# Attention, mixture of experts and a gated feed-forward on one core: the softmax inverse spread through DRAM, and seven products from the second weight piece on

## What was changed

- The softmax sums of a tile are turned by one transpose, inverted on VectorE as a row per head (`inv_t`), written to DRAM and read back broadcast over 64 partitions into `inv_col`, on the queue that also loads the second batch (now one part after each tile).
- `ones` is set first on GpSimd, and TensorE multiplies `ones` 11 times before and 5 times after the first scores.
- `w1_hi` and `w1_lo` no longer share memory with attention, and the first piece's up weights are rounded during the second batch of attention.
- The second batch's up group of piece 0 follows the turned logits at once; some sums of x are made ahead of the copies of the logits.
- Piece 1 is done by seven products.

```diff
-        PLAIN = (0, 1, MS, MS + 1)
+        PLAIN = (0, MS, MS + 1)
...
+                def spread_inverse(n):
+
+                    sp.wait_ge(s_inv, n * 2 + 2)
+                    sp.dma_start(inv_d[n % 2], inv_t[:, :]).then_inc(s_invw, 16)
+                    sp.wait_ge(s_invw, n * 16 + 16)
+                    sp.wait_ge(s_xdiv, 2 + n)
+                    for a in range(2):
+                        sp.dma_start(inv_col[a * D:(a + 1) * D, :, :],
+                                     inv_d[n % 2].rearrange("(x h a) q -> a x h q", a=2, x=1)[a]
+                                     .to_broadcast([D, HP, P])).then_inc(s_icol, 16)
...
-                        pool.wait_ge(s_inv, n * 2 + 2)
-                        pool.wait_ge(s_iturn, n + 1)
-                        pool.tensor_tensor(
-                            out=inv_row[:, :, :],
...
-                if isinstance(s, int) and s in (2, MS + 2):
+                if isinstance(s, int) and s in (1, MS + 2):
                     pool.wait_ge(s_mlo, 6 if s < MS else 12)
...
-                            if i >= 2 and h == 0:
-                                take_inverse(n - 2, inverse_bank(0))
-                            elif h == 0:
-                                with act.If(b):
-                                    take_inverse(QT + i - 2, inverse_bank(0))
+                                    round_up(0, 0, plain=True)
...
             take_outputs(0, 0, 1, range(3, TB))
+            weights(1, 1)
             for b in range(B):
-                relus(1, 1, b, plain=True)
                 round_last(b, 0)
-            weights(2, 2)
-            for s in range(2, PIECES):
+            for s in range(1, PIECES):
                 relus(s, s, 0)
                 relus(s, s, 1)
                 weights(s + 1, s + 1)
...
+            def invert_turned(n):
+
+                dve.wait_ge(s_iturn, n + 1)
+                if n:
+                    dve.wait_ge(s_invw, n * 16)
+                nc.vector.tensor_scalar(inv_t[:, :], bank[2][0:H, 0:P], EPS, None, ALU.add).then_inc(s_inv, 1)
+                dve.wait_ge(s_inv, n * 2 + 1)
+                nc.vector.reciprocal(inv_t[:, :], inv_t[:, :]).then_inc(s_inv, 1)
...
+            def to_first_piece():
+
+                mixes[0] = 0
+                difference(0, B12, B11)
+                less(0, B22, mix_x)
+                copy_logits(1)
+                mix_rest(0, 0, 0)
+                relu_rest(0, 0, 0, 0)
+                difference(0, B22, B12)
+                copy_logits(2)
+                relu_rest(0, 0, 0, 1)
+                relu_rest(0, 0, 0, 2)
...
                 up_plain(0, 0, 0, between=between)
-
+                up_plain(0, 0, 1, between=lambda n: pe.wait_ge(s_sink, 2) if n == 2 else None)
+
+            def busy(n):
+
+                for m in range(n):
+                    pe.matmul(bank[7][:, 0:P], ones[:, :], ones[:, :], start=True, stop=True)
+
+            pe.wait_ge(s_ones, 1)
+            busy(WARM)
...
+                    def turn_sums(i):
+
+                        pe.transpose(bank[2][0:H, 0:P], exp_sum[:, i % 2, :], ident[:, :]).then_inc(s_iturn, 1)
...
-            pe.wait_ge(s_sink, 2)
-            up_plain(0, 0, 1)
             down(0, 0, 0)
...
-                if s == 1:
-                    up_plain(s, s, 0)
-                else:
-                    up_seven(s, s, 0, mixed=0 if s == 2 else None)
+                up_seven(s, s, 0, mixed=0 if s == 1 else None)
```

More of the change, by code:

```diff
@@ L83, in attention_moe_ffn @@
         banded = sb(ctx, "banded", [P, 1], I32)
+        w1_hi = sb(ctx, "w1_hi", [P, 2, 7, 2, P], F32R)
+        w1_lo = sb(ctx, "w1_lo", [P, 2, 7, 2, P], F32R)
         att = ExitStack()
-        split_hi = sb(att, "split_hi", [P, PIECES, KT, 2 * P], F32R)
-        split_lo = sb(att, "split_lo", [P, PIECES, KT, 2 * P], F32R)
+        split_hi = sb(att, "split_hi", [P, 2, KT, 3 * P], F32R)
+        split_lo = sb(att, "split_lo", [P, 2, KT, 3 * P], F32R)
         q_sb = sb(att, "q_sb", [P, QT, HP, P])
@@ L97, in attention_moe_ffn @@
         x_row = sb(att, "x_row", [P, 2, HD])
-        inv_row = sb(att, "inv_row", [P, H, D])
-        inv_col = sb(att, "inv_col", [P, HD])
         neg_max = sb(att, "neg_max", [P, 2, H])
@@ L107, in attention_moe_ffn @@
         score = sb(band, "score", [P, H, 2, P])
+        inv_col = sb(band, "inv_col", [P, HP, P])
+        inv_t = sb(band, "inv_t", [H, P])
         probT = sb(band, "probT", [P, 2, 2, 2, P])
@@ L132, in attention_moe_ffn @@
         moe = ExitStack()
-        w1_hi = sb(moe, "w1_hi", [P, 2, 7, 2, P], F32R)
-        w1_lo = sb(moe, "w1_lo", [P, 2, 7, 2, P], F32R)
+        mixed_hi = sb(moe, "mixed_hi", [P, B, 3, 2, TH], F32R)
+        mixed_lo = sb(moe, "mixed_lo", [P, B, 3, 2, TH], F32R)
+        w_sum = sb(moe, "w_sum", [P, 3, 2, P])
+        kept = sb(moe, "kept", [P, B, 2, TH])
         w2_hi = sb(moe, "w2_hi", [P, 2, 2, HD], F32R)
         w2_lo = sb(moe, "w2_lo", [P, 2, 2, HD], F32R)
-        mixed_hi = sb(moe, "mixed_hi", [P, B, 3, 2, TH], F32R)
-        mixed_lo = sb(moe, "mixed_lo", [P, B, 3, 2, TH], F32R)
         hid_hi = sb(moe, "hid_hi", [P, B, 2, S], F32R)
@@ L141, in attention_moe_ffn @@
         acc = sb(moe, "acc", [P, TT, HD])
-        w_sum = sb(moe, "w_sum", [P, 3, 2, P])
         pair_sum = sb(moe, "pair_sum", [P, TH])
         spare = sb(moe, "spare", [P, 4, TH])
-        kept = sb(moe, "kept", [P, B, 2, TH])
         mix_x = w_sum[:, :, :, :].rearrange("p m k n -> p (m k n)").rearrange("p (k n) -> p k n", k=2)
@@ L181, in attention_moe_ffn @@
         s_xn = sem("s_xn")
-        s_irow = sem("s_irow")
+        s_invw = sem("s_invw")
         s_iturn = sem("s_iturn")
@@ L240, in combined @@
         def combined(s):
-            return 4 * (s - 1) if not isinstance(s, int) or s < MS else 4 * (s - 3)
+            return 4 * s if not isinstance(s, int) or s < MS else 4 * (s - 2)
         def score_keys(h):
@@ L265, in attention_moe_ffn @@
         DIRECT = 2
-        WARM = 12
+        WARM = 11
+        FILL = 5
         BY_ACT = 3
         def split_of(parts, i):
-            return parts[:, i % 2, :, 0:P], parts[:, 2 + i % 2, :, :]
+            return parts[:, i % 2, :, 0:P], parts[:, i % 2, :, P:3 * P]
         def raw_of(i):
@@ L278, in sums_bank @@
             return bank[6 + n % 2]
-        def inverse_bank(n):
-            return bank[1 if n == TT - 1 else 2]
+        inv_d = nc.dram_tensor("inv_d", (2, H, P), F32, kind="Internal").ap()
         def path(eng):
@@ L309, in _ @@
             with sp.If(banded_sp):
[L311 to L316, removed]
+                def spread_inverse(n):
[7 more added lines that the diff above has]
+                                     .to_broadcast([D, HP, P])).then_inc(s_icol, 16)
+                for n in range(TT):
+                    spread_inverse(n)
+                    for part, tiles in enumerate(LOADS):
+                        if tiles.stop == n:
+                            sp.wait_ge(s_pv, 2 + n * HP)
+                            load(1, part)
             with sp.Else():
@@ L384, in _ @@
                                 second_rows(QT + i - 2, i % 2)
-                        pool.wait_ge(s_inv, n * 2 + 2)
-                        pool.wait_ge(s_iturn, n + 1)
-                        pool.tensor_tensor(
-                            out=inv_row[:, :, :],
-                            in0=exp_inv[:, :].rearrange("p (h a) -> p h a", a=1).to_broadcast([P, H, D]),
-                            in1=ones[:, 0:D].rearrange("p (a d) -> p a d", a=1).to_broadcast([P, H, D]),
-                            op=ALU.mult).then_inc(s_irow, 1)
             def combine(s):
@@ L472, in take_last @@
                         .then_inc(s_pta, 1)
[L474 to L478, removed]
                 def first_rows(n, slot):
@@ L523, in _ @@
                                     first_rows(QT + i - 2, i % 2)
-                take_inverse(TT - 2, inverse_bank(TT - 2))
                 take_last(TT - 1, QT - 1)
@@ L528, in _ @@
                 act.wait_ge(s_sc, TT * HP)
-                round_up(0, 0, plain=True)
-                take_inverse(TT - 1, inverse_bank(TT - 1))
                 round_down(0, 0)
@@ L647, in scale_first @@
                         .then_inc(s_scl, 1)
-            weights(1, 1, plain=True)
+            round_mix(0, 0, 0)
             act.sem_inc(s_mcp, 3)
             relu_tile(0, 0, 0, 0, plain=True)
-            for n in range(3):
-                relu_tile(0, 0, 0, n + 1, plain=True)
-                round_mix(0, 0, n)
+            round_mix(0, 0, 1)
+            relu_tile(0, 0, 0, 1, plain=True)
+            relu_tile(0, 0, 0, 2, plain=True)
+            round_mix(0, 0, 2)
+            relu_tile(0, 0, 0, 3, plain=True)
             relus(0, 0, 1, plain=True)
@@ L736, in _ @@
         def _(dve):
-            for s, n in ((s_xdiv, 2), (s_icol, 2), (s_xrest, 2), (s_iturn, 1), (s_tt, 8), (s_tr, 4), (s_pt, 3), (s_pta, 1), (s_pv, 2), (s_xn, 1), (s_xt, 2),
```

(120 more changed lines are left out.)

## The program it belongs to

```python
# B=2, H=8, S=768, D=64; n_global=8, n_local=96
scores = q @ k.T / sqrt(D) + bias              # banded: 96 local keys and 8 global ones
a = exp(scores - max);  a = a / (sum(a) + 1e-9)
x = (a @ v) -> [1536, 512]

logits = x @ w_gate                            # [1536, 8]
P = exp(logits - logits.max())
for _ in range(8):                             # Sinkhorn rounds
    P /= P.sum(1) + 1e-9;  P /= P.sum(0) + 1e-9;  P *= N / E
out = sum_e P[:, e:e+1] * (relu(x @ w1[e]) @ w2[e])      # w1[e]: 512 x 1024

h = out @ w_in                                 # w_in: 512 x 2048
y = (h * sigmoid(1.702 * h)) @ w_out
```

## The kernel as it stood

| what | value |
|---|---|
| time, median of 3 runs | 1368.85 us (1368.12 to 1369.46) |
| the profiled execution: its own time / its span | 1368.29 us / 1366.4 us |
| TensorE busy, share of span | 1347.6 us, 99% |
| VectorE / ScalarE / GpSimd busy | 63% / 37% / 31% |
| chain that ended last | TensorE 95%, VectorE 2%, ScalarE 1%, issue 1% |
| granted TensorE clock, 100 to 110 / 110 to 120 / 120 to 130 us | 1.00 / 0.83 / 1.00 |
| TensorE busy in 90 to 100 / 100 to 110 / 110 to 120 us | 9.06 / 7.95 / 9.35 us |
| ScalarE busy in 60 to 70 / 70 to 80 us (attention) | 10.00 / 9.99 us |
| ScalarE rounding a piece's up weights (L445) | 1.05 us |

### One profiled run, no edit

The page is one execution under the profiler, slowest core; times in us unless marked ns, Lnnn a source line. Parts: engine busy times, 40 slices in busy tenths (PEclk is TensorE's granted clock), DMA queues, the critical chain, the costliest instruction groups (busy, mean ns, idle before and its releaser), DMA issues.

```text
span 1366.4 us, 21229 instructions
## 1 busy us (share of the span) xinstructions
PE 1347.6 (99%) x7222; PEld 1205.0 (88%) x7222; DVE 864.2 (63%) x1625; ACT 505.2 (37%) x1031; POOL 424.2 (31%) x313
## 2 busy tenths in 40 slices
PE   7999999999999999999999999999999999999999
PEld 5777999999999999999999999999999998888888
DVE  6768676656655555565655555565565578666666
ACT  7973224333322222333332222333333255443332
POOL 6660322222333322222233332222223210233320
PEclk9999999999999999999999999999999999999999
DMA  6511100000011100000001110000000110001102
GB/s 254 209 31 32 32 31 32 32 31 32 32 35 42 47 31 31 31 31 31 31 31 45 38 41 31 31 31 31 31 32 31 48 45 1 31 32 47 35 13 93
DMA packets 19090, 60.73 MB, mean 44 GB/s; under 512 B 2624, under 2 KB 3648, under 8 KB 18496
## 3 DMA queue, kind: packets, MB, share of 16 engines
q1 hardware_dynamic: 19008, 59.80, 12.8%
HBM read 56.64 MB, written 3.15 MB: 44 GB/s over the span
## 4 chain that ended last, share of the span: by engine, by line
PE 95%; DVE 2%; ACT 1%; issue 1%; DMA 0%; POOL 0%; SPq 0%; ACTq 0%; DVEq 0%; POOLq 0%
PE bank L1384 16%; PE bank L1385 16%; PE bank L1386 16%; PE bank L1325 14%; PE bank L1328 14%; PE bank L1327 14%; PE bank L1458 2%; PE bank L1443 2%; PE bank L1421 1%; PE bank L1424 0%; PE bank L1467 0%; DMA gate_raw<-w_gate 0%; PE bank L1288 0%; DVE bank L1029 0%; DVE hid_lo L1034 0%
## 5 line engine op out<-in xcount | busy, mean ns | idle before, releaser
L1384 PE MATMUL bank<-w_hi,hid_hi 128*128 128x512 f32 x960 | 374.4, 390 | 1.3 <-DVE hid_lo L1034 1.3
L1386 PE MATMUL bank<-w_hi,hid_lo 128*128 128x512 f32 x960 | 373.7, 389 | 0.0
L1385 PE MATMUL bank<-w_lo,hid_hi 128*128 128x512 f32 x960 | 373.7, 389 | 0.0
L1112 DVE SCALAR_TENSOR_TENSOR acc<-bank,prob,acc 128x512 f32<-128x512 f32 x336 | 252.1, 750 | 177.9 <-PE bank L1386 176.1
L415 POOL TENSOR_TENSOR w_lo<-raw_up,w_hi 128x1024 fp32r<-128x1024 f32 x40 | 97.4, 2435 | 786.5 <-ACT w_hi L445 786.5
L1325 PE MATMUL bank<-xT_hi,w_hi 128*128 128x384 f32 x704 | 237.8, 338 | 4.6 <-issue 2.4
L1328 PE MATMUL bank<-xT_hi,w_lo 128*128 128x384 f32 x704 | 237.3, 337 | 0.0
L1327 PE MATMUL bank<-xT_lo,w_hi 128*128 128x384 f32 x704 | 236.8, 336 | 0.3 <-issue 0.3
L553 ACT COPY spare<-bank 128x384 f32<-128x384 f32 x72 | 34.6, 480 | 526.6 <-PE bank L1328 526.6
L1386 PEld LDWEIGHTS bank<-w_hi,hid_lo 128*128 128x128 f32 x960 | 180.2, 188 | 37.6
L1384 PEld LDWEIGHTS bank<-w_hi,hid_hi 128*128 128x128 f32 x960 | 180.3, 188 | 37.5 <-issue 1.7
(11 more groups left out here) (131 smaller groups left out, 1568.2 us busy)
## 6 DMA issues: line engine op xcount, KB each, us to landing
raw_up<-w_up SPq DMA_DIRECT2D x40, 512.0 KB, 3.3
raw_dn<-w_down SPq DMA_DIRECT2D x40, 512.0 KB, 3.3
k_sb<-k_band SPq DMA_DIRECT2D x6, 512.0 KB, 6.9
v_sb<-v_band SPq DMA_DIRECT2D x6, 512.0 KB, 7.7
y<-acc SPq DMA_DIRECT2D x12, 256.0 KB, 2.1
q_sb<-qT SPq DMA_DIRECT2D x8, 256.0 KB, 4.6
k_sb<-k_band SPq DMA_DIRECT2D x2, 1024.0 KB, 10.3
v_sb<-v_band SPq DMA_DIRECT2D x2, 1024.0 KB, 12.3
```

Source lines behind the costliest of these rows:

```text
L1112: last = nc.vector.scalar_tensor_tensor(out=acc[:, i, :], in0=y, scalar=share, in1=acc[:, i, :], op0=ALU.mult, op1=ALU.add)
L1384: pe.matmul(dst, hi, w2_hi[:, j % 2, f, :], start=(f == 0), stop=False)
L1385: pe.matmul(dst, hi, w2_lo[:, j % 2, f, :], start=False, stop=False)
L1386: last = pe.matmul(dst, lo, w2_hi[:, j % 2, f, :], start=False, stop=(f == 1))
```

## Timing with the edit

The edit cost 1.6% of the run time.

With the change the kernel takes 1390.71 us (1390.22 to 1391.84), against 1368.48 us for the kernel before in the same comparison: ratio 1.0165, with a 95% interval of 1.0153 to 1.0178. It is 22 us slower. The span of the profiled execution grew from 1366.4 to 1388.4 us.

The account below looks back on a forecast made before the run. TensorE was taken to bound the kernel nearly everywhere, with ScalarE nearly as full. Later second piece 6.9, low clock 2, matmuls -2.1, attention -3.5 and start -2 summed to about +1.3 us: 1370.0 us, between 1365.0 and 1374.5.

Parts of the forecast that it names:

- a balance of +1.3 us: Whole kernel: 6.9 + 2 - 2.1 - 3.5 - 2 us, inside the 0.2% band; chance of the same time 0.45.
- Attention: Twelve query tiles: one transpose for four, a copy and a spreading product less, 0.44 us each, 3.5 us gained in all.
- The other terms: Outside attention: second piece 6.9 us later, low clock 2 us, matmuls saved 2.1 us, start gaining 2 us.
- a slower end: In attention: the inverse's trip through DRAM holds VectorE, giving 1374 us or more; chance of slower 0.33.
- The end of attention: Handover to the first piece: turned logits at about 107.2 us, with no wait for the last inverse counted.
- The start: First eight score products, 2.01 us against 1.06 us later: warm matmuls should bring about 2 us.
- The handover to the second up group: First piece: group starts at about 107.2 us, not 110.37, without low clock; the piece ends 5.2 us sooner.
- The second piece: Its start: TensorE idles some 12 us for sums, rounding and remainders, starting 6.9 us later; 12 matmuls save 2.1 us.
- gains of 10.7 us: Counted savings: 5.2 us by the first piece's end, 3.5 us in attention, 2 us at the start.

## Looking back

### Why the prediction was wrong

The change made the kernel 22 us slower for two causes of about equal size: the trip of the softmax inverse through DRAM meets large loads, and delays the loads behind it, and so holds attention; and the second piece waits about 13 us for sums that only the third piece used to need. Put back alone, the old inverse with its old order of loads took the kernel from 1390.7 to 1379.6 us; in the kernel before, the DRAM trip alone cost 0.93% (1380.4 against 1367.4 us) and the seven products in the second piece alone 0.96% (1381.1 us).

The forecast was a balance of +1.3 us, and it missed by 20.9 us. Attention, counted as a gain of 3.5 us, cost 11.1 us: 14.6 us of the miss. The other terms added to +4.8 us, and with the old inverse they came to +11.2 us: 6.4 us, in the start and in the handover to the second up group.

- **Attention: the step that failed.** The prediction counted 3.5 us gained there (one transpose for four, a copy and a product less), took the trip through DRAM as free, and named it only as the way to a slower end. A gain per tile of about that size is there: with the large loads out of the way a tile took 6.45 us, where ten tiles of the kernel before, with its loads, took 6.78 us each, read from its turned inverses at 20.03 and 87.87 us. But the first inverse is written at 15.9 us, when the loads of the whole first batch and of the first weights have been issued on the same queue; its 4 KB landed after 10.3 us, where a write with nothing in flight took 1.2 us. Four later writes met the second batch's loads and took 3 to 6.6 us, and the last of those loads, issued behind them, kept ScalarE waiting 2.16 us. The tiles took 7.72 us each, and the first piece began 7.8 us later than before, where 3.5 us of attention and 2 us of the start should have been saved. The loads stand in the kernel and in its profile; the sum asked what the trip removes and not what is in flight when it is made.
- **The end of attention.** The prediction had the last inverse arrive in time. It is inverted at 99.8 us and multiplied at 105.9 us, TensorE turned the logits after a wait of 3.72 us, and the 7.8 us of delay became 11.6. With the old inverse that wait was 1.24 us, and with the trip kept but the large loads away 3.38 us: some 2 us here are the trip itself and no load.
- **The start.** It counted 2 us for warm matmuls, from eight score products that took 2.01 us at first and 1.06 us later, 0.95 us less. They did take 1.06 us with the warm matmuls ahead of them, and it brought nothing: with the old inverse kept, the first turned inverse came at 19.89 us against 20.03, and in the kernel with only the seven products added, which starts as before, at 19.19. (The granted clock of 10 to 20 us reads 1.00 before and after, so what made the first products slow is not shown.) A load of keys that landed at 13.1 us and ScalarE's exponentials set that start.
- **The handover to the second up group.** It counted 5.2 us by the end of the first piece, for TensorE and for the chain of sums alike: the second up group at 107.2 us in place of 110.37, and no low clock. With the old inverse that group began at 109.40 us, with no low clock; the first down product came 2.5 us sooner (118.21 against 120.71 us), and TensorE was done with the first piece only 1.2 us sooner (136.38 against 137.60 us). The sums put ahead of the logits delay VectorE's last copy, and TensorE waits for it. The chain of sums gained as little: VectorE was ahead by 6.9 us, then waited 6.21 us for the logits' maximum, which TensorE makes behind the first batch's down group, and its last sum came 1.2 us sooner (139.80 against 141.03 us).
- **The second piece: the mechanism right, the start mis-sized.** It said that TensorE would idle some 12 us there, for weight sums whose buffer is held until VectorE has made its sums of x, then a rounding and two remainders. TensorE idled 12.95 us behind that chain, with one link more: VectorE's remainder of the last x, which ran 2.53 us beside GpSimd's splitting and ended at 159.71 us, 0.8 us after GpSimd's second remainder. But the start was to come 6.9 us later than before, 5.2 us of gain included; with the old inverse it came 11.8 us later (149.36 against 137.60 us). From its first product on, the second piece took 33.1 us against 33.5 us: twelve matmuls fewer (2.1 us), less what the low clock after the gap took back.

So the balance of +1.3 us stood on gains of 10.7 us (5.2, 3.5 and 2) of which the runs show about 1, and left out a loss in attention. The two numbers that differ most are the 5.5 us that attention and its start should have given and the 7.8 us that they cost.

The Trainium skill, "DMA: Bandwidth & Descriptors", section "Issuing engines are not separate DMA queues", says that transfers started by different engines run on the same 16 DMA engines and interleave, and that issuing from several engines saves only the time of issuing. With the second batch's loads issued by ScalarE on its own queue, the reads agree with the first: 256 KB of them still came late (VectorE waited 3.84 us for one pair), and the kernel took 1396.0 us against 1390.7 us with the change. The writes differ from the second: with no load ahead of them on their own queue the later ones hardly waited, 11.3 us for all writes in place of 23.6, and 10.6 of it the first tile's.

What stays open: no run separated the writes that land late from the loads that are issued late behind them. A kernel in which the weight sums have a buffer of their own, or in which VectorE makes its sums ahead of the logits' maximum, was not tried, so how much of the 13 us either causes is not shown.

### What to carry to other kernels

A round trip through DRAM in place of work on a busy engine is priced by what is in flight when it is made: list the bytes that the same queue, and then any queue, has outstanding at that moment, and take the quiet landing time (here 1.2 us for the write, some 3 us for the read) only where the list is empty. Before a cheaper algorithm is moved one stage forward, follow its inputs back: a stage that saves 12 matmuls (2 us) cannot pay for 13 us of waiting for sums that the next stage gets for nothing. A slow operation at the start is worth only what the chain of waits gives back, and there the chain ran through a load and ScalarE.

### What the runs showed of the hardware

A 4 KB write to DRAM took 10.3 us behind the loads of the start and 1.2 us alone. With the second batch's loads moved to another queue the later writes no longer waited, but 256 KB of reads beside such a load took 7 to 9.1 us in place of some 3. VectorE's sums of two SBUF inputs took 3.08 us instead of 0.96 us while GpSimd split weights beside them, with no wait recorded at them. And a 16 KB load of gate weights went from 3.9 to 10.0 us when another queue was given large loads at the same time.
